# Feed-forward tokens in five chunks of 462 columns instead of six of 384

## The diff under test

Both layers take the tokens in five chunks. The chunk is 462 columns, so that five chunks are 2310 columns; each of the four blocks of `xT` gets six more columns, which GpSimd sets to zero once and which the last chunk takes along. The last store leaves them out. All tiles as wide as a chunk become 462 wide (a PSUM bank holds 512). The host side gives the compiler a smaller scratch area for dynamic DMA, 1024 bytes.

```diff
-    chunk = 384
-    n_chunks = n_tok // chunk
+    n_chunks = 5
+    chunk = 2 * -(-n_tok // (2 * n_chunks))
+    n_pad = n_chunks * chunk
+    in_end = n_tok - (n_chunks - 1) * chunk
...
-        xT = sb("xT", [P, k_tiles * n_tok])
+        xT = sb("xT", [P, k_tiles * n_pad])
...
-            return xT[:, bass.ds(c * chunk + k * n_tok, chunk)]
+            return xT[:, bass.ds(c * chunk + k * n_pad, chunk)]
...
-            last = slice((n_chunks - 1) * chunk, n_tok)
+            last = slice((n_chunks - 1) * chunk, (n_chunks - 1) * chunk + in_end)
...
+            nc.gpsimd.memset(xT[:, :].rearrange("p (k t) -> p k t", k=k_tiles)[:, :, n_tok:n_pad], 0.0
+                             ).then_inc(x_pad_ok, 1)
...
-                at = (p % k_tiles) * n_tok + (p // k_tiles) * seq
+                at = (p % k_tiles) * n_pad + (p // k_tiles) * seq
...
+            act.wait_ge(x_pad_ok, 1)
             chunk_hi(0, n_chunks - 1)
...
-    nc = bacc.Bacc("TRN2", target_bir_lowering=False, num_devices=1)
+    nc = bacc.Bacc("TRN2", target_bir_lowering=False, num_devices=1, dynamic_dma_scratch_size=1024)
```

More of the change, by code:

```diff
@@ L46, in build @@
     late_slots = ff_tiles - ATTN_SLOTS
-    assert n_pairs * seq == n_tok * k_tiles and n_chunks * chunk == n_tok
+    assert n_pairs * seq == n_tok * k_tiles and 0 < in_end <= chunk <= 512
     last_pair = n_pairs - 1
@@ L114, in build @@
         pads_ok = sem("pads_ok")
+        x_pad_ok = sem("x_pad_ok")
         w_bd_zero = sem("w_bd_zero")
```

## What the kernel has to compute

```python
q_p, k_p = phi(q), phi(k)                 # phi: projection, minus max|.|, exp(+), exp(-)
num = q_p @ (k_p.T @ v); den = q_p . sum(k_p) + 1e-6
x = (num / den)                           # 2304 tokens x 512
h = x @ moe_w_in                          # 512 x 2048
x = where(h > 0, h, exp(min(h, 0)) - 1) @ moe_w_out      # 2048 x 512
h = x @ moe2_w_in
out = (h * clip(h + 3, 0, 6) / 6) @ moe2_w_out
```

## The kernel as it stood

| | us |
|---|---|
| median of 3 runs (lowest, highest) | 1034.69 (1033.31, 1034.77) |
| span of the profiled execution | 1032.9 |
| its TensorE busy time, PE | 1026.4 (99%) |
| DVE, ACT, POOL busy | 379.9, 360.4, 270.6 |

### One profiled run, no edit

How to read it: one execution, slowest core, us unless ns; L and a number is a source line. 1 busy time by engine, 2 the same in 40 slices (tenths; PEclk the granted TensorE clock), 3 DMA queues, 4 the chain that set the end, 5 groups by cost and what they waited for, 6 DMA issues and landing times.

```text
span 1032.9 us, 17295 instructions
## 1 busy us (share of the span) xinstructions
PE 1026.4 (99%) x6642; PEld 1025.5 (99%) x6642; DVE 379.9 (37%) x599; ACT 360.4 (35%) x645; POOL 270.6 (26%) x247
## 2 busy tenths in 40 slices
PE   8999999999999999999999999999999999999998
PEld 8999999999999999999999999999999999999998
DVE  5777777754232332322423455121121121211211
ACT  2454445434232322322323445233232332322322
POOL 1444333222222222222222222212222222222221
PEclk9999999999999999999999999999999999999999
DMA  3333333212000000000000232000000000000000
GB/s 89 93 104 106 106 109 109 69 53 82 1 1 1 1 0 0 0 0 0 0 0 0 81 122 82 1 1 32 1 30 0 0 30 0 30 0 0 30 0 30
DMA packets 31303, 36.05 MB, mean 35 GB/s; under 512 B 19889, under 2 KB 23089, under 8 KB 31281
## 3 DMA queue, kind: packets, MB, share of 16 engines
q1 hardware_dynamic: 31120, 35.69, 10.9%
q10 hardware_dynamic: 160, 0.07, 0.0%
HBM read 31.03 MB, written 4.72 MB: 35 GB/s over the span
## 4 chain that ended last, share of the span: by engine, by line
PE 99%; DVE 0%; DMA 0%; ACTq 0%; issue 0%
PE h_ps L690 39%; PE out_ps L708 39%; PE kv_ps L614 7%; PE num_ps L639 6%; PE proj_ps L589 6%; PE qT_ps L626 2%; PE qT_ps L649 1%; DMA w_twice<-w_phi 0%; DVE u L454 0%; DVE row_max L446 0%; DVE xT L505 0%; DVE w_bd_lo L549 0%; ACTq L299 0%; DVE w_bd_hi L545 0%
## 5 line engine op out<-in xcount | busy, mean ns | idle before, releaser
L288 POOL TENSOR_TENSOR g_lo<-g_buf,g_hi 128x384 fp32r<-128x384 f32 x192 | 194.4, 1013 | 617.3 <-ACT g_hi L385 617.3
L708 PE MATMUL out_ps<-g_lo,w_hi_a 128*128 128x384 f32 x576 | 193.6, 336 | 0.0
L708 PE MATMUL out_ps<-g_hi,w_hi_a 128*128 128x384 f32 x576 | 193.5, 336 | 0.0
L708 PE MATMUL out_ps<-g_hi,w_lo_a 128*128 128x384 f32 x576 | 193.4, 336 | 0.0
L690 PE MATMUL h_ps<-x_lo,w_hi_a 128*128 128x384 f32 x576 | 193.3, 336 | 0.0
L690 PE MATMUL h_ps<-x_hi,w_lo_a 128*128 128x384 f32 x576 | 193.2, 335 | 0.0
L690 PE MATMUL h_ps<-x_hi,w_hi_a 128*128 128x384 f32 x576 | 192.6, 334 | 0.0
L537 DVE SCALAR_TENSOR_TENSOR g_buf<-t_buf,h_ps 128x384 f32<-128x384 f32 x96 | 53.2, 554 | 302.1 <-ACT t_buf L380 302.1
L385 ACT ACTIVATE g_hi<-g_buf 128x384 fp32r<-128x384 f32 x192 | 101.0, 526 | 131.7 <-DVE g_buf L530 68.4
L524 DVE TENSOR_SCALAR t_buf<-h_ps 128x384 f32<-128x384 f32 x96 | 53.5, 558 | 199.2 <-PE h_ps L690 199.2
L380 ACT ACTIVATE t_buf<-h_ps,half_col 128x384 f32<-128x384 f32 x96 | 55.8, 582 | 203.0 <-PE h_ps L690 202.4
(11 more groups left out here) (68 smaller groups left out, 1457.1 us busy)
## 6 DMA issues: line engine op xcount, KB each, us to landing
w_stage<-w_slots SPq DMA_DIRECT2D x32, 512.0 KB, 3.3
qk_raw<-qk SPq DMA_DIRECT2D x32, 288.0 KB, 4.2
v_ones<-v SPq DMA_DIRECT2D x32, 145.0 KB
out<-xT SPq DMA_DIRECT2D x5, 768.0 KB, 3.5
out<-xT SPq DMA_DIRECT2D x4, 192.0 KB, 2.0
w_twice<-w_phi ACTq DMA_DIRECT2D x2, 32.0 KB, 3.4
```

The source lines that it names most:

```text
L288: nc.gpsimd.tensor_tensor(g_lo[:, j % G_BUFS, :], g_buf[:, j % 2, :], g_hi[:, j % G_BUFS, :].bitcast(F32), ALU.subtract).then_inc(g_lo_ok, 1)
L708: last = nc.tensor.matmul(out_ps[:, k, 0:chunk], a[:, cols], b[:, j % G_BUFS, :], start=(j == 0 and i == 0), stop=(j == ff_tiles - 1 and i ...
```

## Expected

The prediction took TensorE to bound the kernel: 7.3 us gained in the layers' matmuls, less 0.2 us at the end and 0.3 us at the start, sum to -6.8 us. That gives 1027.9 us, range 1025.5 to 1030.8.

## Measured

The kernel now needs 0.71% more time.

| | before | after |
|---|---|---|
| median, us (lowest, highest) | 1034.0 (1033.26, 1034.77) | 1041.45 (1040.6, 1042.19) |
| span of the profiled execution, us | 1032.9 | 1038.9 |
| matmuls of the feed-forward layers | 4608 | 3840 |

The change makes the kernel slower by 0.71%: ratio 1.0071, 95% interval 1.0057 to 1.0085. The page of the kernel after: PE is busy for 99% of the span, as before, and PEld for 91% instead of 99%.

A forecast was written before the change was run, and what follows sets the result against it.

The forecast's parts named there:

- TensorE alone sets the time there: Feed-forward layers: PE is busy throughout at granted clock 1.00; the vector engines, far below that, should not show.
- the size of the pitch: Layers' matmuls at 462 columns: 206.0 to 206.6 ns from start to start, columns plus about 13.5 ns.
- the forecast gain of 7.3: TensorE in the layers: 4608 matmuls at 173.5 ns, 799.5 us, become 3840 at 206.3 ns, 792.2 us.
- The strongest way to the other side: Layers: 1848-byte tile rows slow TensorE's reads or writes; pitch 210 ns, 806.4 us, kernel about 1042 us; slower 0.07.
- The small terms: Losses outside the matmul stream: perhaps 0.2 us at the end and, as a guess, 0.3 us at the start.
- the last two DVE copies: End of the kernel: two copies of 0.54 us each grow by a fifth, costing perhaps 0.2 us.
- The guess of 0.3 us lost at the start: Start of the layers: the longer split of the first chunk costs 0.3 us.

## Looking back

### Why the prediction was wrong

The main cause: a matmul of 462 columns cost 17.7 ns on average beside its columns, not the 13.6 ns that one of 384 cost, and this went with its size. In one layout (rows 512 elements apart, the same addresses modulo 512 bytes by the sizes of the tiles) the number of columns was changed, and with it the number of chunks (six of 384, four of 512, five of the others). The pitch is 300 us over the number of matmuls in them, the extra is the pitch less the columns at 2.4 GHz, and PEld is the weight loads:

| columns | pitch, ns | extra, ns | share of the time in which PEld is busy |
|---|---|---|---|
| 384 | 173.6 | 13.6 | 100% |
| 400 | 180.3 | 13.6 | 100% |
| 448 | 204.5 | 17.8 | 92% |
| 462 | 210.5 | 18.0 | 90% |
| 480 | 217.9 | 17.9 | 86% |
| 512 | 230.8 | 17.5 | 81% |

The extra of 17.5 to 18.0 ns is an average over cheap and costly matmuls: those with an extra below 17 ns average 13 to 15 ns, those above it about 20, at every size. The costly ones make up 5 to 7% up to 400 columns in this layout and 60 to 71% from 448 on. So the larger size did not add 4 ns to each matmul; it made far more of them costly. What makes a matmul costly is open.

Point by point:

- That TensorE alone sets the time there was right. In the changed kernel PE is busy for all of each 100 us stretch at a granted clock of 1.00, and no wait came in.
- The failed step is the size of the pitch: the prediction took the cost beside the columns to stay at 12.5 to 13.5 ns at a larger size. It drew a line through the projection's matmuls of 256 columns (119.2 ns) and the layers' of 384 (173.5 ns), where the pitch is the time from the start of one matmul to the start of the next, and read 206 to 206.6 ns at 462 columns. Measured are 210.2 ns. 3840 x 210.2 = 807.2 us stand against the forecast 792.2, and 15.0 us more than undo the forecast gain of 7.3. The change would have broken even at 4608 x 173.6 / 3840 = 208.3 ns, only 2 ns above the forecast: the sum hung on a size that no row showed, and a chance of 0.87 for faster was too high for that.
- Both sizes of the line lie below the step. The two measured pitches were shorter than the weight loads beside them (188 ns at 384 columns, 0.18 us for the projection's, which also has 116 weight columns instead of 128); the extrapolated one was longer. The average extra steps up between 400 columns (180.3 ns) and 448 (204.5 ns), where the pitch passes 188 ns and PEld begins to have gaps. That the weight load is the reason is not shown: no run separated the two, and it cannot be all of it, since some matmuls of 512 columns, far beyond that, still started 226 ns apart, 13 ns beside their columns.
- The strongest way to the other side had the right time, about 1042 us for 1041.45, and the wrong reason. It blamed rows of 1848 bytes. With 462 columns and rows of 1856 or 2048 bytes the kernel took 1039.56 and 1041.75 us, against 1034.6 and 1034.77 for the kernel before beside them: 209.8 and 210.5 ns, so in these layouts the rows account for at most 0.4 of the 4 ns. That its number came out is luck. Where rows lie is not harmless, though. With rows of 1560 instead of 1536 bytes the kernel with 384 columns went to 175.5 ns and to 1042.75 us (ratio 1.0085, interval 1.0069 to 1.0102).
- The small terms: the last two DVE copies grew by 0.18 us (1.08 to 1.26), as forecast (0.2). The stretch from the start of the last matmul to the end grew by 0.35 us in all. The guess of 0.3 us lost at the start was right as well: the split of the first chunk grew from 2.79 to 3.28 us and the last projection came 0.25 us later against the ones before it. The profiled execution hides this, since its layers began 1.3 us earlier than before (221.77 against 223.07 us): the first projection ran at 118 ns a matmul and not at 213, and kernels with six and with five chunks showed either start.

The Trainium skill's page "TensorE: Matmul & The Clock Gate", section "Back-to-back issue gap", gives N/2.4 + 2.5 ns for an isolated matmul at full clock. As an estimate by that formula, both kernels' matmuls would take the same 748.8 us (4608 x 162.5 and 3840 x 195.0). The streams of this case do not agree: they show 13.6 and 17.7 ns beside the columns in place of 2.5. The section also says that in a stream of weight loads and matmuls both set the spacing, at N=512 about 131 ns; here, with fp32r operands, it was 230.8 ns.

### What to carry to other kernels

Fewer, wider matmuls save a fixed cost each only if that cost stays the same at the wider size; work out the pitch at which the change breaks even (here 208.3 ns against a forecast of 206) before trusting an extrapolation. Where one engine is busy for all of a stretch, count its instructions over some hundred us: over 300 us that gave the pitch to 0.2 or 0.3 ns here, and a change of pitch shows there and in no wait. Two sizes below a step say nothing of a size above it; one short run of the new size says it at once. An average pitch can hide two speeds: look at single starts before calling it a cost of each matmul.

### What the runs showed of the hardware

- For fp32r matmuls of 128 x 128 weights, each with its own weight load, the average cost beyond the columns was 13.6 ns at 384 and 400 columns and 17.5 to 18.0 ns from 448 to 512, at a granted clock of 1.00. By single starts, matmuls with less than 17 ns average 13 to 15 ns and the others about 20; above 17 ns were 5 to 7% at 384 and 400 columns (rows 384 or 512 elements apart) and 60 to 71% from 448 to 512 (rows 462 or 512 apart).
- Where the rows of the moving operand lie matters in part: at 384 columns rows 390 elements apart cost 1.9 ns more per matmul than rows 384 or 512 apart (175.5 against 173.6 ns).
- At 512 columns two speeds stood side by side: 226 ns in parts of the blocks where tokens and weights have the same address modulo 512 bytes by the sizes of the tiles, 233 ns in other parts and where they are 32 bytes apart. At 384 columns the same 32 bytes cost next to nothing (173.6 ns over all), and at 462 a common phase did not help (210.5 ns). Why is open.
